# First chunks of the first expert tile's product placed between the last gate logits

**Profile.** The page is one execution under the profiler, slowest core; times in us unless marked ns, Lnnn a source line. Parts: engine busy times, 40 slices in busy tenths (PEclk is TensorE's granted clock), DMA queues, the critical chain, the costliest instruction groups (busy, mean ns, idle before and its releaser), DMA issues.

```text
span 595.8 us, 10243 instructions
## 1 busy us (share of the span) xinstructions
PE 565.5 (95%) x3096; PEld 465.1 (78%) x3097; DVE 333.2 (56%) x931; ACT 241.9 (41%) x456; POOL 122.5 (21%) x135
## 2 busy tenths in 40 slices
PE   3799998999988999999999999999999999999997
PEld 2677976878767888888658788888888888888886
DVE  3877689687852674623676755453534434533333
ACT  3578765654411462421327323334333333332331
POOL 5666645204700000100100412004100000200000
PEclk9999999889999999999999999999999999999999
DMA  7989744883564542831125500000100000100001
GB/s 157 187 157 202 154 92 128 315 341 147 202 218 179 177 169 87 303 120 35 42 100 212 213 1 0 1 0 1 71 2 0 2 0 1 72 0 1 0 1 70
DMA packets 62103, 61.98 MB, mean 104 GB/s; under 512 B 45488, under 2 KB 45744, under 8 KB 61040
## 3 DMA queue, kind: packets, MB, share of 16 engines
q1 hardware_dynamic: 57184, 47.52, 28.0%
q0 software_dynamic: 3440, 11.32, 5.0%
q10 hardware_dynamic: 1440, 2.64, 1.4%
HBM read 48.58 MB, written 12.89 MB: 103 GB/s over the span
## 4 chain that ended last, share of the span: by engine, by line
PE 86%; DVE 6%; DMA 3%; issue 2%; ACT 2%; DVEq 0%; ACTq 0%; SPq 0%; POOL 0%; POOLq 0%
PE bank L2194 22%; PE bank L2181 22%; PE bank L2012 11%; PE bank L1985 10%; PE bank L1846 3%; PE bank L1819 2%; PE bank L1871 2%; PE bank L1889 2%; PE bank L1855 2%; DMA x_all<-sorted_x 1%; PE bank L1997 1%; PE bank L1881 1%; PE bank L1973 1%; PE bank L2132 1%; PE bank L2088 1%
## 5 line engine op out<-in xcount | busy, mean ns | idle before, releaser
L2181 PE MATMUL bank<-parts 128*128 128x512 f32 x576 | 139.7, 391 | 0.4 <-DVE parts L1496 0.4
L2194 PE MATMUL bank<-parts 128*128 128x512 f32 x576 | 138.2, 389 | 0.0
L2194 PEld LDWEIGHTS bank<-parts 128*128 128x128 f32 x576 | 108.1, 188 | 22.5
L2181 PEld LDWEIGHTS bank<-parts 128*128 128x128 f32 x576 | 107.4, 188 | 22.8 <-issue 0.6
L1496 DVE TENSOR_TENSOR parts<-arena,parts 128x512 fp32r<-128x512 f32 (+1 forms) x108 | 78.1, 755 | 77.2 <-ACT parts L950 75.4
L2012 PE MATMUL bank<-parts 128*128 128x512 f32 x312 | 77.0, 398 | 1.4 <-DVE parts L1496 1.1
L1985 PE MATMUL bank<-parts 128*128 128x512 f32 x312 | 76.6, 401 | 1.1 <-DVE parts L1496 1.1
L1985 PEld LDWEIGHTS bank<-parts 128*128 128x128 f32 x312 | 58.7, 192 | 13.5 <-issue 1.6
L2012 PEld LDWEIGHTS bank<-parts 128*128 128x128 f32 x312 | 56.9, 188 | 13.1 <-DVE parts L1496 1.5
L950 ACT ACTIVATE parts<-arena 128x512 fp32r<-128x512 f32 x48 | 30.2, 630 | 83.2 <-PE bank L2194 83.2
L1496 DVE TENSOR_TENSOR parts<-bank,parts 128x512 fp32r<-128x512 f32 x52 | 35.2, 687 | 43.6 <-ACT parts L940 19.7
(11 more groups left out here) (247 smaller groups left out, 659.3 us busy)
## 6 DMA issues: line engine op xcount, KB each, us to landing
mid<-in_moe_w SPq DMA_DIRECT2D x16, 512.0 KB, 5.8
arena<-in_moe_w SPq DMA_DIRECT2D x16, 512.0 KB, 6.3
arena<-in_moe_w_ch SPq DMA_DIRECT2D x2, 2048.0 KB, 7.6
arena<-in_moe_w_ch SPq DMA_DIRECT2D x4, 1024.0 KB, 9.2
arena<-in_k SPq DMA_DIRECT2D x16, 192.0 KB, 3.3
arena<-in_q SPq DMA_DIRECT2D x16, 192.0 KB, 4.0
mid<-in_v SPq DMA_DIRECT2D x16, 192.0 KB
x_all<-folded_y SPq DMA_DIRECT2D x6, 512.0 KB, 6.5
```

Of the source, the lines that this page charges most:

```text
L2181: last = pe.matmul(bank[2 + f % 2][:, 0:GN], w[:, f % 2, r], x[:, par, c, :], start=(c == 0 and w is m1_hi and x is cT_hi), stop=(c == DC ...
L2194: last = pe.matmul(bank[4 + t][:, :], x[:, f % 2, r], w[:, f % 2, :], start=(f == 0 and x is g_hi and w is m2_hi), stop=(f == MC - 1 and w ...
```

**Old kernel.**

| | before |
|---|---|
| time, median of 3 runs | 598.1 us (597.14 to 598.88) |
| the profiled execution, and its span | 598.04 us, 595.8 us |
| PE busy | 565.5 us (95%) |
| VectorE (DVE) busy | 333.2 us (56%) |
| ScalarE (ACT) busy | 241.9 us (41%) |
| chain that ended last | PE 86%, DVE 6%, DMA 3% |

**Computes.**

```python
x = attention(q, k, v)                      # 1536 tokens x 512
logits = x @ w_gate                         # 8 experts
e = argmax(logits), or the expert of the token before where sigmoid(x @ w_local) >= 0.5
h = np.maximum(x[b, s] @ w1[e], 0.0)        # 512 -> 1024
out[b, s] = p[e] * (h @ w2[e])              # 1024 -> 512
```

**Change tried.** SyncE reads the four row numbers after it has asked for the first two chunks of w1 instead of before. ScalarE and VectorE make the upper and lower parts of the first expert tile's rows sooner. TensorE transposes those rows one logits earlier, and multiplies chunk 0 ahead of the logits of tile `ST + 4`, chunk 1 ahead of those of `ST + 5`, and chunk 2 behind them. The number that `first_layer` loads from the table is loaded once.

```diff
--- before.py
+++ after.py
@@ -511,10 +511,10 @@
 
             sp.wait_ge(table_ok, 1)
             e = expert(0)
-            at = [first_row(n) for n in range(ROUND)]
             sp.wait_ge(vsum_ok, PAIRS)
             for c in range(2):
                 load_w1(e, c, w1_first[c])
+            at = [first_row(n) for n in range(ROUND)]
             sp.wait_ge(scattered[0], 16 * ST)
             for n in range(ROUND):
                 sp.wait_ge(zeroed_first[n], 16)
@@ -819,8 +819,8 @@
             gate_rows(ST + 3)
             upper_first(w1_hi, w1_raw, w1_first, w1_hi_ok, 1)
             gate_rows(ST + 4)
+            split_x(0)
             gate_rows(ST + 5)
-            split_x(0)
             for c in (2, 3):
                 upper_first(w1_hi, w1_raw, w1_first, w1_hi_ok, c)
             for c in range(2):
@@ -1522,11 +1522,11 @@
             fetch_logits(ST + 2)
             lower_first(w1_lo, w1_raw, w1_hi, w1_hi_ok, w1_lo_ok, 0)
             fetch_logits(ST + 3)
-            lower_first(w1_lo, w1_raw, w1_hi, w1_hi_ok, w1_lo_ok, 1)
             rows_landed(0)
             dve.tensor_copy(meta_next, xs(0)[:, DM:DM + 2]).then_inc(meta_in, 1)
+            split_x(0)
+            lower_first(w1_lo, w1_raw, w1_hi, w1_hi_ok, w1_lo_ok, 1)
             fetch_logits(ST + 4)
-            split_x(0)
             fetch_logits(ST + 5)
             for c in range(2, DC):
                 lower_first(w1_lo, w1_raw, w1_hi, w1_hi_ok, w1_lo_ok, c)
@@ -1973,8 +1973,9 @@
                     last = pe.transpose(bank[0][:, P * c:P * c + P], xs(at)[:, P * c:P * c + P], ident)
                 last.then_inc(x_ps, 1)
 
-            def first_layer(n, chunks=range(DC)):
-                k = pe.value_load(table_i[0:1, bass.ds(T_ORD + n, 1)], min_val=0, max_val=2 * E)
+            def first_layer(n, chunks=range(DC), k=None):
+                if k is None:
+                    k = pe.value_load(table_i[0:1, bass.ds(T_ORD + n, 1)], min_val=0, max_val=2 * E)
                 pe.wait_ge(xlo_ok, n + 1)
                 for c in chunks:
                     pe.wait_ge(w1_lo_ok, DC * k + DC + c + 1)
@@ -1986,6 +1987,7 @@
                                              stop=(c == DC - 1 and w is w1_lo))
                         if c == DC - 1:
                             last.then_inc(h_ps, 1)
+                return k
 
             def turn_hidden(n, halves=range(2)):
                 for half in halves:
@@ -2016,20 +2018,21 @@
             pe.wait_ge(lg_sb, ST + 1)
             logits(ST + 2)
             turn_gate(ST + 4)
-            pe.wait_ge(lg_sb, ST + 2)
+            pe.wait_ge(lg_sb, ST + 3)
+            turn_rows(0, 0)
             logits(ST + 3)
             turn_gate(ST + 5)
-            pe.wait_ge(lg_sb, ST + 3)
-            turn_rows(0, 0)
+            pe.wait_ge(table_ok, 1)
+            pe.wait_ge(lg_sb, ST + 4)
+            order = first_layer(0, range(1))
             pe.wait_ge(pT_sb, ST * PAIRS + TWO)
             logits(ST + 4)
+            first_layer(0, range(1, 2), order)
             logits(ST + 5)
-            pe.wait_ge(table_ok, 1)
-            pe.wait_ge(lg_sb, ST + 4)
-            first_layer(0, range(3))
+            first_layer(0, range(2, 3), order)
             spread_codes(1, 0)
             spread_codes(1, 1)
-            first_layer(0, range(3, DC))
+            first_layer(0, range(3, DC), order)
             turn_rows(1, 1)
             turn_hidden(0)
             first_layer(1, range(2))
```

**Outcome.** Change in run time: +0.67%.

| | before | changed |
|---|---|---|
| time, median | 598.88 us (7 runs, 596.42 to 601.7) | 602.92 us (7 runs, 601.4 to 618.29) |
| ratio to before | | 1.0067, 95% interval 1.0043 to 1.0091 |
| the profiled execution, and its span | 598.04 us, 595.8 us | 605.22 us, 603.0 us |
| PE busy | 565.5 us | 571.6 us |
| chain that ended last | PE 86%, DVE 6%, DMA 3% | PE 83%, DMA 6%, DVE 5% |

The change makes the kernel about 4.0 us slower. One of the seven runs of the changed kernel, 618.29 us, was in the slow state that some executions show and is left out of the ratio. The profiled execution of the changed kernel stands 7.2 us above the one of before, but 2.25 us of that lie ahead of the change: VectorE writes the expert table to the loader at 103.73 us before and at 105.98 us after, although nothing there was altered.

What follows compares the result with a forecast made beforehand. TensorE, 95% busy, was taken to carry the first tile's delay to the end: 2.1 us later, or 3.2 if the clock returned only at 124.3. The forecast was 598.1 + 2.3 = 600.4 us, range 598.0 to 602.8.

Steps and rivals of the forecast that it cites:

- The mechanism I gave: VectorE behind the last logits: 4.0 us of ordered work, now covered only by chunk 2, which itself waits about 1.4 us.
- earlier weights gain nothing: Weight loads ahead of the first tile: asking sooner gains nothing, as the products waited for none.
- The step that failed: TensorE's clock at the first tile: chunk 0 near 118 us may return it near 121.3, worth at most 1.5 us.
- the sum: First tile: chunk 0 from 118.0 us, last logits to 124.7, codes 128.7, chunk 3 near 131.2 against 129.1 before.
- separate terms: First tile: clock return worth at most 1.5 us; VectorE's 4.0 us behind the last logits, with chunk 2 waiting about 1.4.
- A term put at nothing: First rows' transposes on TensorE: moving them earlier only swaps places, with chunk 0 able to start near 118 us.
- A small slip: Kernel before, first tile: clock came back about 3.3 us after the dense 512-column products began at 121.06 us.
- The strongest way to the other side: Mixed order avoids half clock from 114.8 us on; first tile ends about 0.5 us earlier, 597.6 us; faster given 0.12.

**Why the direction was right and the size wrong.**

Times with "after the write" are counted from VectorE's write of the expert table, which comes 103.7 to 106.3 us into the span for reasons ahead of the change. "The first product" is the first expert tile's product by w1; its end is taken at VectorE's first read of it.

**What came as forecast.** The kernel became slower, 602.9 us against 598.9, a difference of 4.0 us, where I had forecast 2.3: 600.4 us with an upper bound of 602.8. About 0.8 us of the distance is the kernel before itself, 598.1 us in its first runs and 598.9 in all. The mechanism I gave is real: VectorE fetches the last logits, then makes the lower parts of w1's chunks 2 and 3, then the routing codes, 4.0 us in all, and only one chunk of TensorE's work was left to cover them. TensorE waited 1.4 us for the lower part of chunk 2, as forecast, and the codes' transposes began 4.1 us after the fetch. With those lower parts made ahead of the last two fetches and TensorE's order kept, TensorE no longer waited there, the first product ended 1.2 to 1.7 us sooner, and the kernel took 601.5 us. That earlier weights gain nothing came out too: asked for first in the kernel before, they gave 598.5 us (ratio 0.9947 to 1.001).

**The step that failed** is the one on the clock: "the first chunk can start near 118 us instead of 121, so the clock may return near 121.3", 17.6 us after the write, a gain of up to 1.5 us, or at worst near 124.3, 20.6 us after it. It came back 23.9 us after the write in one profile and 30.9 in another, against 20.8 in the kernel before. So chunk 1 and the last logits, which the sum had at full clock, ran at half: 2.9 us for the chunk instead of 1.4, 1.7 us for the last logits instead of 1.0. I had taken it that the first dense chunk starts the return, whatever comes behind it. What stands behind it here is a gate logits, whose products have 9 columns. Why the return was late is not shown. The kernel before with one such logits between chunks 0 and 1 (and with the weights asked for first and the lower parts of chunks 2 and 3 made early) had the clock back at 24.1 us and took 601.45 us (ratio 1.0008 to 1.0063), as the reading that the light logits put off the return would have it; but that is one profile, and the same kernel profiled twice differed by 7 us.

**The main cause of the outcome** is that the last logits came later and what stands behind them did not get shorter by as much. Two chunks of six 512-column products were put ahead of the last logits, at half clock and 2.9 us each; with the later start of chunk 0 the fetch came 24.4 us after the write instead of 17.5, 6.9 us later. Behind the fetch TensorE had two chunks less to do, but there VectorE's 4.0 us, the codes and chunk 3 then set the pace: 7.0 to 7.5 us instead of 7.9. Together the first product ended 6.0 to 6.5 us later than before.

The half clock makes this worse but is not the main part of it. Twelve dense products that do nothing held the clock at full through this stretch, both in the changed kernel and in the kernel before. At full clock the fetch came at 21.0 us in the changed order and 17.1 in the old one, 7.0 us were left behind it in both, and the first product ended at 28.0 against 24.1 us. So 3.9 of the 6.0 to 6.5 us remain with the clock at full, and the half clock adds the other 2.1 to 2.6. (These are one profile of each kernel with added products, and the second six of the twelve stand ahead of different logits in the two.) In the times the clock's part is not seen at all: 602.5 us against 597.7 at full clock (ratios 1.0062 and 0.9991 to the kernel before), 602.9 against 598.9 without the added products.

**The two causes act on each other.** Chunks 0 and 1 together ahead of the logits brought the clock back 20.6 us after the write, but it fell again at 24.0, while TensorE waited for VectorE: 603.9 us. VectorE's lower parts early alone: 601.5 us. Both: 600.2 us, no longer distinguishable from the kernel before (0.9998 to 1.005), and the first product 27.1 us after the write. I had added the two as separate terms. That the wait lets the clock fall is argued, not shown: the same wait of 1.4 us came at full clock in five profiles, and the clock fell in it or soon behind it in three.

**A term put at nothing.** I let chunk 0 start at 118.0 us, 14.3 us after the write; it started at 15.7 to 15.9. I had written that the early transposes of the first rows "only swap places". They waited 0.7 us for the rows' transfer, and with early rows as the only alteration of the kernel before they waited 2.9 us and the kernel took 602.6 us.

**The sum against the measurement.** The forecast's sum put the last logits' end 21.0 us after the write and the end of chunk 3 at 27.5; they came at 24.4 and, by TensorE's own last product, at 30.6 to 31.9. Of the 3.4 us missed at the first point, 1.4 are the late start of chunk 0 and 2.0 the clock behind it; behind that point I had 6.5 us and it took 6.2 to 7.4. A small slip stands at its start: the rows give the clock's return in the kernel before as 3.5 us after the first 512-column product, not 3.3, which changes nothing behind it.

On the way to the end, 1.5 of the 6.5 us came back in the first pair of profiles at the fifth expert tile, some 50 us later, whose transposes waited for their rows' transfer for 2.5 us before and 1.0 after. In the second profile of the changed kernel that wait was 3.1 us, and the clock then fell for 6.8 us; there the end came 8.2 us later than before, counted from the write, and 5.0 us later in the first pair. So the 1.5 us are not a property of the change, and from profile to profile the end moves by what happens at the fifth tile. Why the median difference is 4.0 us, less than in either pair, was not resolved.

**The strongest way to the other side**, that the mixed order keeps the clock from falling at all, did not occur: it fell 10.2 to 10.4 us after the write in both profiles of the changed kernel, ahead of the first moved instruction. In two kernels with added dense products it did not fall in this stretch.

**What to carry to other kernels.**

Before work is moved ahead of a point that another engine waits for, add up what that engine does behind the point. Here it is 7.0 us from the last logits to the end of the first product once VectorE sets the pace, so two chunks moved ahead of the logits put off the fetch by their whole length and took 0.4 to 0.9 us from what stands behind it. Put ahead of such a point only what must stand there. And ask at which clock moved work will run: the same six products cost 2.9 us at half clock and 1.4 to 1.65 us at full.

**What the runs showed of the hardware.**

**TensorE's clock fell while the engine was never idle.** In the kernel before it is busy 2.00 of 2.00 us in every window from 108 to 130 us, and the granted clock drops to 0.50 at about 114.3 us, amid gate logits (9 columns) and transposes (128 columns). With twelve products of 512 columns spread among them it stayed at 1.00 until the first product was done, which was 1.3 us sooner. The Trainium skill, "TensorE: Matmul & The Clock Gate", section "What's actually happening", says that the clock gate has two levels, 1.2 and 2.4 GHz. The traces agree, with windows of 0.50 or 1.00 and means between them only where it changes, and six products at 2.92 us or at 1.64. The same page, section "HAM oscillation — how this bites in real kernels", tells of a clock that falls because TensorE idles for a transfer between groups of products. The fifth expert tile's wait for its rows, some 75 to 84 us after the table's write, is such a case here: of five profiles with a wait of 2.2 to 3.2 us, four have the clock at half for 3.4 to 6.8 us there (the kernel before, with 2.5 us of wait, does not), and of nine with 0.8 to 1.6 us none has. With chunks 0 and 1 together the clock also fell during a wait for VectorE (busy 0.61 of 2.00 us, granted clock 1.00 ahead of it and 0.50 behind), though the same wait passed without a fall in two other profiles. The fall at 114.3 us is not of that kind.

**The moment of the fall is not fixed.** It came 8.4 to 8.6 us after the table's write in three profiles and 10.2 to 11.3 us in the others in which it fell, although TensorE's work up to there was the same. In the three early ones the clock had already been at half once ahead of the write, from 5.3 to 1.6 us before it; in ten of the other eleven it had not. Two profiles of one kernel had the clock back 7 us apart. A time to the end of the first product that is read from a single profile is uncertain by what this makes of it, 0.5 us in the one kernel that was profiled twice.

**A transfer asked for later landed sooner.** The first rows, asked for 6.5 us after the table's write with two weight chunks asked for well ahead, were there at 11.8 us; asked for at 5.2 us, 1.2 us behind those chunks, they were there at 13.7. From issue to use that is 5.2 us (4.7 to 5.7 in the profiles with this order in which TensorE waited for the rows) against 8.5 us, the latter in the changed kernel with the row numbers read first and in the kernel before with early rows alike. That they share the transfer capacity with those 1,024 KB is my explanation, and was not tried by itself.
